# One call's two orders at the start and at the end: flag ahead of the tables, tables in two column parts, the last product on VectorE, and three moves among the experts

## The edit

Ten edits in four places. Beginning: the queries' first halves signal on a semaphore of their own (`s_first_q`), and the first transposes wait for that alone; VectorE's L1850 moves from ahead of the flag to behind it; everything behind the flag is done for the first 128 columns and then for the other 512, with one semaphore each for the tables (`s_bias_first` for step 0, `s_bias` from step 1 on); ScalarE makes its small part ahead of the first eviction and the large one between the third and the fourth; TensorE does `score(0)` ahead of the fourth round. End of attention: step 47's product goes from GpSimd to VectorE, on a semaphore `s_norm_end`; both `norm_low` of group 0 move one step later, behind it. Experts: `positions` goes one hidden block later, `pair_row_low(2)` ahead of `counts()`, row 5 from matmul 10 to 13 and `turn_one` from 17 to 18. End: GpSimd's last waits go; VectorE waits for the last single scatter and writes two columns, SyncE waits for the last pair scatters.

```diff
@@ sp_moe, at its end
+            for i in (2 * E - 2, 2 * E - 1):
+                sp.wait_ge(sems["scT%d" % (i % 3)], 16 * (i // 3 + 1))
@@ pe_moe
             pe_experts(pe, {0: lambda: turn_rows(NG - 1), 2: lambda: logits(NG - 1), 3: lambda: logits_sum(NG - 1),
-                            6: lambda: positions(NG - 1)})
+                            7: lambda: positions(NG - 1)})
@@ pool_experts, at its end
-            pool.wait_ge(sems["sc1"], (before + n) * 16)
-            settle(5)
-            pair_added(2 * E - 2)
-            pair_added(2 * E - 1)
@@ pe_experts
-            one(0, before, 2, xe_rest, {2: row(4), 10: row(5), 17: lambda: turn_one(before + 2)}, 4)
+            one(0, before, 2, xe_rest, {2: row(4), 13: row(5), 18: lambda: turn_one(before + 2)}, 4)
@@ dve_experts
+            pair_row_low(dve, 2)
             counts()
-            pair_row_low(dve, 2)
...
                 loop_one(e, n, before)
+            dve.wait_ge(sems["sc1"], (before + n) * 16)
+            nc.vector.memset(short, 0.0)
@@ pe_dense (not taken with these limits)
-            pe.wait_ge(s_first, 64)
+            pe.wait_ge(s_first_q, 32)
+            pe.wait_ge(s_first, 32)
@@ sync
-                                 src[0, side].rearrange("(t p) d -> p t d", p=P)[:, 0:QT // 2]).then_inc(s_first, 16)
+                                 src[0, side].rearrange("(t p) d -> p t d", p=P)[:, 0:QT // 2])\
+                        .then_inc(s_first_q if raw is rawq else s_first, 16)
@@ gpsimd
-                    if w + 2 < UB:
+                    if w + 2 < UB - 1:
                         normalize(w + 2)
@@ tensor
-                if m == 0 and r == 0:
-                    pe.wait_ge(s_first, 64)
+                if m == 0 and r < 2:
+                    pe.wait_ge(s_first_q if r == 0 else s_first, 32)
...
                 if w == 0:
                     pe.wait_ge(s_identr, 1)
+                    pe.wait_ge(s_bias_first, 2)
+                if w == 1:
                     pe.wait_ge(s_bias, 2)
...
-                pe.wait_ge(s_norm, w + 1)
+                if w < UB - 1:
+                    pe.wait_ge(s_norm, w + 1)
+                else:
+                    pe.wait_ge(s_norm_end, 1)
...
-                for r in range(ROUNDS):
+                for r in range(3):
                     prep(0, r)
                 score(0)
+                prep(0, 3)
                 score(1)
@@ scalar
-            def far_bias(h):
+            def far_bias(h, c=slice(0, BW)):
                 if h == 1:
-                    act.wait_ge(s_dist, 1)
-                nc.scalar.activation(bias[:, h], dist, ACT.Copy, scale=-(2.0 ** (-8.0 * (h + 1) / H))).then_inc(s_bias, 1)
+                    act.wait_ge(s_dist, 1 if c.stop == P else 2)
+                nc.scalar.activation(bias[:, h, c], dist[:, c], ACT.Copy, scale=-(2.0 ** (-8.0 * (h + 1) / H)))\
+                    .then_inc(s_bias_first if c.stop == P else s_bias, 1)
...
+                far_bias(1, slice(0, P))
                 prep(0, 0)
                 prep(0, 1)
-                far_bias(1)
                 prep(0, 2)
+                far_bias(1, slice(P, BW))
                 prep(0, 3)
@@ vector
-            link(nc.vector.tensor_tensor(rel, rel, dist, ALU.add))
...
-            link(nc.vector.tensor_scalar(glob, kpos, nG, BIG * 2.0 ** H, ALU.is_ge, ALU.mult))
-            link(nc.vector.scalar_tensor_tensor(out=keep, in0=rel, scalar=nL, in1=glob, op0=ALU.is_ge, op1=ALU.mult))
-            nc.vector.scalar_tensor_tensor(out=dist, in0=rel, scalar=nL, in1=keep, op0=ALU.min, op1=ALU.add)\
-                .then_inc(s_dist, 1)
-            dve.wait_ge(s_dist, 1)
-            nc.vector.tensor_scalar(bias[:, 0], dist, -(2.0 ** (-8.0 / H)), None, ALU.mult).then_inc(s_bias, 1)
+            for c, done, tables in ((slice(0, P), 1, s_bias_first), (slice(P, BW), 2, s_bias)):
+                link(nc.vector.tensor_tensor(rel[:, c], rel[:, c], dist[:, c], ALU.add))
+                link(nc.vector.tensor_scalar(glob[:, c], kpos[:, c], nG, BIG * 2.0 ** H, ALU.is_ge, ALU.mult))
+                link(nc.vector.scalar_tensor_tensor(out=keep[:, c], in0=rel[:, c], scalar=nL, in1=glob[:, c], op0=ALU.is_ge,
+                                                    op1=ALU.mult))
+                nc.vector.scalar_tensor_tensor(out=dist[:, c], in0=rel[:, c], scalar=nL, in1=keep[:, c], op0=ALU.min,
+                                               op1=ALU.add).then_inc(s_dist, 1)
+                dve.wait_ge(s_dist, done)
+                nc.vector.tensor_scalar(bias[:, 0, c], dist[:, c], -(2.0 ** (-8.0 / H)), None, ALU.mult).then_inc(tables, 1)
...
-                    if w in (RMS + 15, RMS + 16):
-                        norm_low(dve, 0, w - RMS - 15)
+                    if w == UB - 2:
+                        dve.wait_ge(s_rinv, UB)
+                        p = prob[:, (UB - 1) % 3]
+                        nc.vector.tensor_tensor(p, p, rinv[:, (UB - 1) % 4].unsqueeze(2).to_broadcast([P, 2, CW]), ALU.mult)\
+                            .then_inc(s_norm_end, 1)
+                    if w >= UB - 2:
+                        norm_low(dve, 0, w - UB + 2)
```

More of the change, by code:

```diff
@@ L247, in attention_moe_kernel @@
         s_qk, s_v = [sem("s_qk0"), sem("s_qk1")], [sem("s_v0"), sem("s_v1")]
-        s_dist = sem("s_dist")
+        s_dist, s_bias_first, s_first_q = sem("s_dist"), sem("s_bias_first"), sem("s_first_q")
         s_glob = sem("s_glob")
@@ L253, in attention_moe_kernel @@
         s_norm, s_den, s_rinv = sem("s_norm"), sem("s_den"), sem("s_rinv")
+        s_norm_end = sem("s_norm_end")
         s_ptA, s_ptD, s_pv, s_xA, s_xB = sem("s_ptA"), sem("s_ptD"), sem("s_pv"), sem("s_xA"), sem("s_xB")
@@ L1933, in _ @@
                 dve.wait_ge(s_xB, UB // 4)
-                dve.wait_ge(s_norm, UB)
+                dve.wait_ge(s_norm, UB - 1)
+                dve.wait_ge(s_norm_end, 1)
                 nc.vector.memset(slot[:, 0, 0:1], 0.0).then_inc(sems["att"], 1)
```

## The computation

```python
# attention over S=768, B=2, H=8, D=64; keys kept: the first n_global=8, and 0 <= rel < n_local=96
scores = q @ k.T / sqrt(D) - slope[h] * dist     # dist = rel, n_local for global keys
a = softmax(where(keep, scores, -1e9))           # x = a @ v, as rows of 512
# dense gated block, 1536 rows, 512 -> 1536 -> 512
xn = x / rms(x) * rms_g
y = (silu(xn @ w_gate) * (xn @ w_val)) @ w_out
# 8 experts, two of them for each row, 512 -> 1024 -> 512
noisy = y @ w_router + log1p(exp(y @ w_noise)) * noise
out[rows of e] += gate * (relu(y @ w1[e]) @ w2[e])
```

## The kernel as it stood

| | |
|---|---|
| median of three runs | 798.52 us |
| the profiled execution | 799.29 us |
| its span in the trace | 797.5 us |
| TensorE busy | 97% of the span |
| VectorE, ScalarE, GpSimd busy | 48%, 40%, 26% |
| mean granted TensorE clock | 0.993 |

### Profiler output for the unedited kernel

One profiled execution on the slowest core, in us unless ns is written; L12 is line 12 of the kernel. 1 busy time (PEld: TensorE's weight loads), 2 busy tenths in 40 slices (PEclk: granted clock), 3 DMA queues, 4 the chain that ended last, 5 costly groups with the idle time before them and its releaser, 6 DMA issues.

```text
span 797.5 us, 11486 instructions
## 1 busy us (share of the span) xinstructions
PE 770.9 (97%) x4294; PEld 625.9 (78%) x4294; DVE 380.1 (48%) x716; ACT 321.5 (40%) x626; POOL 206.5 (26%) x275
## 2 busy tenths in 40 slices
PE   6999989999999999999999999999999999999993
PEld 4777657887878887878888887798898989897882
DVE  4777783553624235343245553545263454454421
ACT  4677874441334123351134542434242444343310
POOL 5468750000000300002300135151234322232320
PEclk9999999999999999999999999999999999999997
DMA  9878403510010000100323365347154464555320
GB/s 174 212 154 267 110 22 110 157 56 0 1 53 1 0 1 1 53 1 1 106 60 132 109 181 115 107 100 195 28 179 109 125 167 126 155 163 129 77 30 10
DMA packets 76378, 75.29 MB, mean 94 GB/s; under 512 B 46302, under 2 KB 53982, under 8 KB 76320
## 3 DMA queue, kind: packets, MB, share of 16 engines
q1 hardware_dynamic: 68560, 61.64, 26.9%
q0 software_dynamic: 7760, 12.89, 8.4%
HBM read 62.32 MB, written 13.75 MB: 95 GB/s over the span
## 4 chain that ended last, share of the span: by engine, by line
PE 89%; DVE 4%; issue 3%; ACT 2%; POOL 1%; DMA 1%; POOLq 0%; ACTq 0%
PE banks L512 25%; PE banks L543 13%; PE banks L1049 10%; PE banks L1070 10%; PE banks L1112 8%; PE banks L1078 4%; PE banks L1091 4%; PE banks L1682 3%; PE banks L1714 2%; PE banks L1694 2%; PE banks L1654 2%; DMA stage<-in_moe_w_dram 1%; PE banks L1678 1%; PE banks L1040 1%; PE banks L1026 1%
## 5 line engine op out<-in xcount | busy, mean ns | idle before, releaser
L512 PE MATMUL banks<-XN,W_mid 128*128 128x512 f32 x552 | 134.8, 397 | 0.0
L512 PEld LDWEIGHTS banks<-XN,W_mid 128*128 128x128 f32 x552 | 103.5, 188 | 25.7 <-issue 1.0
L403 POOL DMA_INDIRECT slots<-entry,slot_x x24 | 24.5, 1020 | 266.5 <-DVE slot_x L834 260.1
L1070 PE MATMUL banks<-W_mid,XN 128*128 128x512 f32 x240 | 72.6, 400 | 0.0
L512 PE MATMUL banks<-XN,W 128*128 128x512 f32 x288 | 70.5, 398 | 0.0
L512 PEld LDWEIGHTS banks<-XN,W 128*128 128x128 f32 x288 | 53.5, 188 | 14.4 <-issue 2.0
L649 ACT ACTIVATE HT<-act_b 128x512 fp32r<-128x512 f32 x36 | 22.8, 633 | 96.2 <-DVE act_b L755 88.1
L1599 POOL TENSOR_TENSOR prob<-prob,rinv 128x512 f32<-128x512 f32 (+1 forms) x48 | 48.8, 1016 | 41.9 <-DVE rinv L1882 41.8
L1112 PE MATMUL banks<-W_mid,XN 128*128 128x512 f32 x180 | 56.5, 405 | 0.0
L753 DVE TENSOR_TENSOR act_b<-act_b,banks 128x512 f32<-128x512 f32 x36 | 24.7, 686 | 64.7 <-ACT act_b L642 60.7
L933 POOL DMA_INDIRECT out_dram<-xT x16 | 27.5, 1717 | 105.7 <-DVE xT L1251 86.2
(11 more groups left out here) (230 smaller groups left out, 1435.8 us busy)
## 6 DMA issues: line engine op xcount, KB each, us to landing
stage<-in_moe_w_dram SPq DMA_DIRECT2D x64, 512.0 KB
rawv<-in_v_dram SPq DMA_DIRECT2D x16, 192.0 KB, 3.8
out_dram<-zrow SPq DMA_DIRECT2D x1, 3072.0 KB, 12.7
moe_rows<-xT SPq DMA_DIRECT2D x12, 256.0 KB, 2.5
rawq<-in_q_dram SPq DMA_DIRECT2D x14, 192.0 KB, 3.6
rawk<-in_k_dram SPq DMA_DIRECT2D x14, 192.0 KB, 4.3
stage<-in_moe_w_gate_dram SPq DMA_DIRECT2D x4, 512.0 KB
stage<-in_moe_w_val_dram SPq DMA_DIRECT2D x4, 512.0 KB
```

What stands on the lines that cost most here:

```text
L512: last = nc.tensor.matmul(bank[2 * kind + n % 2][:], up_weight(kind, hw, k, c), xn[:, hx, k, :], start=(m == 0 and k == 0), stop=(m == 2 a ...
L1070: last = nc.tensor.matmul(bank[5 + t][:], he_pair[:, k, hh, t * P:(t + 1) * P], w2_part(e, hw, k), start=(q == 1), stop=(q == 24))
```

## A guess before measuring

TensorE, busy 97% of the span, was taken as the bound, so only its idle or low clock pays. 0.35 + 1.19 + 0.1 + 0.4 = 2.04 off the median 798.52 gave 796.5 us, range 794.8 to 798.4.

## Measured

| | before | after |
|---|---|---|
| median of six runs | 798.36 us (797.87 to 798.74) | 793.72 us (793.36 to 794.4) |
| the profiled execution | 799.29 us | 793.37 us |
| its span | 797.5 us | 791.6 us |
| mean granted TensorE clock | 0.993 | 0.996 |

The two profiled executions differ by 5.9.

A forecast was written before the change was run, and what follows sets the result against it.

The forecast's parts named there:

- The flag: Beginning: without the 0.83 us addition ahead of it, the flag comes 0.86 earlier and TensorE can start at 6.10.
- the wait for the second halves until about 8.0: Beginning: TensorE reaches the third transposes at 7.5 and waits for the last second-half load, leaving about 0.1 of 0.86.
- The 0.35: Beginning: step 1's scores come 0.37 earlier through the new order, taken as 0.35 because of the clock's rise.
- all is covered, with 0.35 to spare: Beginning: VectorE and ScalarE feed the new order in time, 0.35 to spare at the tightest; otherwise the 0.37 goes.
- (c): Beginning: the clock rises later, each low-clock step costing 0.47; slower, 800.2 at eight steps; chance 0.09 for above 798.3.
- (d): Beginning: the clock rises one step or two earlier, 0.5 to 1 more gain, 795.5 to 796; chance 0.20 with rival (b).
- End of attention: Last turning: with step 47's product on VectorE, TensorE's 1.19 of idle goes and the later subtractions cost nothing.
- rival (a): Attention's end or the start: that gain is lost to a wait held as covered; 797.7 without the 1.19; chance 0.31.
- Ranks and row 3: Experts: idle of 0.55 and 0.78 goes, but TensorE waits 1.3 longer at the second pair's hidden block 4; experts' gain 0.1.
- Row 5: Experts: the 0.70 wait is filled, but the next block's weight load waits for VectorE, which does not move.
- The end: Last 12 us: GpSimd's leaving goes under the last scatter's landing; 0.4 taken, 0.2 of it small things.
- rival (b): Experts keep their 2.0, or GpSimd's leaving is worth 1 to 2: 794.6 to 795.5; chance 0.20 with (d).

The follow-up runs named there:

- a_begin_back: The changed kernel, with declared bounds on the numbers loaded for an expert, with every edit of the beginning undone: 795.04 us, ratio 0.9957 to the kernel before.
- the control: The changed kernel with declared bounds on the two numbers each engine loads for an expert, run twice: 793.85 and 794.38 us, ratios 0.9952 and 0.995.
- a_ctrl_2: Second run of the changed kernel with declared bounds on the two numbers each engine loads for an expert: 794.38 us, ratio 0.995.
- flag_free: The changed kernel with those declared bounds, its flag made by four operations with two tensor inputs in place of six: 794.61 us, ratio 0.9952.

## Looking back

### Why the forecast was wrong, point by point

**What bounds the kernel.** Right: all that moved the time was idle of TensorE, or lay behind its last matmul.

**The flag.** The step that failed is that with the 0.83 us addition gone from ahead of the flag, the flag comes 0.86 earlier. It came 0.00 earlier. The copy's 0.34 in the earlier trace rows was not its own time either: alone it takes 0.17. The trace of before could have warned: L1849 took 1.19 for 640 elements, with GpSimd at work beside it, where L1864, an operation of the same kind and size, takes 0.54. The step behind it, the wait for the second halves until about 8.0, was right as a mechanism: it shows at 8.27 and 8.19 once the flag is early.

**Order of step 0 and the clock.** The 0.35 counted on an early flag. With the flag where it was, step 0's scores start 0.6 sooner and step 1's at 11.07 as before; the fourth round fills the difference. In the trace the order is worth 0.00 up to the rise; `a_begin_back`'s ratio is 0.0006 above the controls', inside the interval, so the medians don't tell 0 from 0.35. The step "all is covered, with 0.35 to spare" failed with the flag: the distances are ready at 10.35 and not 9.1, the second tables at 10.82 and 11.01 and not 9.6 and 9.8. Of that 0.86 is the flag, the rest VectorE's small parts, 0.23 to 0.35 each where 0.23 was taken. The profiled difference of 0.39 came from the rise of the clock, whose moment varies by 8 us between executions with the same beginning. The prediction named that as something its one trace could not show; the Trainium skill, page "TensorE: Matmul & The Clock Gate", section "What's actually happening", has the check of activity run free of the kernel. The executions agree in so far as the rise does not follow the work, with 10.4 to 18.6 for the same work; the spread of half a microsecond that the same section gives for it is far too small here. Rivals (c) and (d) both put a shift of the rise down to the change; none shows (17.6 here, 9.7 and twice 18.5 with the old beginning), though three executions of the old and nine of the new can't exclude a small one. What sets the moment stays open.

**End of attention.** Right in mechanism and size: 1.19 forecast; the last turning comes 1.65 - 0.39 = 1.26 sooner in the profiles, 1.20 of idle returns with the edit undone, and 1.0 is in the medians, within their noise. Rival (a), given back, did not happen here.

**Ranks and row 3.** With the weights in time the sum was too low (0.1 against 0.6), and the place of the new wait was wrong. Right was that VectorE's later outputs don't move: the low half of row 3 starts at 464.34 before and 462.55 after, 1.79 sooner with everything 1.76 sooner. But TensorE needs that half at the start of the second pair, ahead of hidden block 4, and had 0.7 of slack there, not none. Of 0.55 + 0.78 it gives 0.93 back there; that leaves 0.40, and where the other 0.2 of the stretch's 0.6 comes from is not told apart. The 0.36 of idle that I took for the place where all is given back came of a late piece of weights in that execution. Where the piece is late again, in `a_ctrl_2`, the forecast's 0.1 does hold (0.12), though by two waits, 0.94 ahead of the pair and 0.39 at hidden block 4, and not by one of 1.3 more.

**Row 5.** Right: 0 forecast, 0.00 measured; the 0.70 of idle becomes 0.50 ahead of the next block.

**The end.** This is the step that took the forecast out of its range, and it was mis-sized, not misunderstood: 0.4 was taken, 2.4 to 3.4 is what it measures (2.6 by all traces). Its excess of 2.0 to 3.0 is most or all of the miss of 2.6; the misses at the beginning (0.35 too much) and on the ranks (up to 0.5 too little) are small and opposite. The stated ends, 0 and the 3.0 that GpSimd idles, did hold it in the trace, and rival (b) had 1 to 2. The choice "near the low end, as most of the 6.4 is likely common to all engines" rested on no row. It was half true: 3.8 of the 6.4 stay whether VectorE or ScalarE leaves last, the other 2.6 come with GpSimd. The 0.2 of small things in the term (two waits of 0.05, a slower wake-up) no run shows by itself.

**Sum.** End 2.9 (the middle of 2.4 to 3.4), attention 1.0 to 1.2, ranks 0 to 0.6, rows and beginning 0: 3.9 to 4.7, against 4.64. With 2.6 for the end it is 3.6 to 4.4; the ratio's interval, 0.9936 to 0.996, is 3.2 to 5.1 us, so neither is ruled out.

### What to carry to other kernels

Ask of a kernel's last microseconds which engine leaves last, and let it be none that is dear to end: a wait for the last DMA can stand on any engine. Where a stretch shows no instruction and its bounds lie far apart, as 0 and 3.0 here, the forecast should not settle near one end without a row; an experiment of one added wait prices it. And before an instruction is taken off a chain, look whether the one behind it has a duration out of line with its size: it may be held by another engine, and then it stretches into the gap.

### What the runs showed of the hardware

- With GpSimd last to leave, the span ended 6.4 to 6.6 us behind the last instruction, whatever it waited for last; with VectorE, or VectorE and ScalarE, it was 3.8.
- A VectorE copy of 128x2, and a TENSOR_SCALAR of 128x128, were held beside GpSimd's memsets (1.20 against 0.17; 0.62 against 0.29), while operations with two tensor inputs were not (0.16, 0.35). One TENSOR_SCALAR beside two other memsets was not held either (0.29).
- GpSimd's product and VectorE's subtraction, two inputs each, did not run side by side: the one that started second took 1.94 for 1.04, or 1.97 for 1.21, and the first kept its time. The Trainium skill, page "GPSIMD Engine Reference", section "8. Key points", says that GpSimd shares its SBUF interfaces with VectorE, with contention for VectorE's two-port mode or two SBUF inputs. Product and subtraction agree with it; the memsets, beside which operations with two inputs kept their time, do not. Whether the held single-input operations ran in a two-port mode no run here shows.
- Eight loads of 96 KB issued within 2.2 us by two engines took 3.2 to 4.2 us each to land, against 2.4 to 2.6 one behind the other from one engine: TensorE waits for the first keys until 7.68, where `flag_free` met no wait for them at 6.22.
- The run-to-run spread of one kernel here (792.7 to 795.7 for the control) has at least two visible sources: the clock's rise, worth up to 2.5 by the end of attention (116.23 against 118.72), and late pieces of weights, worth 0.6 at one place in the new order and 0.2 in the old.
